# Expert columns, rank tables, last expert group and four scatters: four small moves in a fused FFT, mixture-of-experts and channel-mix kernel

**Profiler page.** The page is one execution under the profiler, slowest core; times in us unless marked ns, Lnnn a source line. Parts: engine busy times, 40 slices in busy tenths (PEclk is TensorE's granted clock), DMA queues, the critical chain, the costliest instruction groups (busy, mean ns, idle before and its releaser), DMA issues.

```text
span 1423.1 us, 25350 instructions
## 1 busy us (share of the span) xinstructions
PE 1368.5 (96%) x7940; PEld 1200.1 (84%) x7940; DVE 1142.7 (80%) x2001; ACT 876.2 (62%) x1728; POOL 247.8 (17%) x218
## 2 busy tenths in 40 slices
PE   8999898999999999999999879999999999999998
PEld 7888787989998988898998868888888888888886
DVE  4777787889888888888888578878787878888784
ACT  2665385666776766676767466656565656566563
POOL 2144536552331121111121100000000000000000
PEclk9999999999999999999999989999999999999999
DMA  8334377899767786777686223131222213131301
GB/s 245 83 97 133 123 224 236 262 334 293 262 215 236 226 276 222 248 236 227 223 281 224 76 45 60 31 59 30 51 38 38 51 30 59 30 59 30 59 15 30
DMA packets 203753, 202.67 MB, mean 142 GB/s; under 512 B 184921, under 2 KB 186823, under 8 KB 194952
## 3 DMA queue, kind: packets, MB, share of 16 engines
q1 hardware_dynamic: 193080, 176.36, 43.6%
q0 software_dynamic: 9552, 25.28, 5.1%
q10 hardware_dynamic: 1056, 0.26, 0.1%
HBM read 161.61 MB, written 41.15 MB: 142 GB/s over the span
## 4 chain that ended last, share of the span: by engine, by line
PE 80%; DVE 8%; issue 4%; DMA 3%; ACT 3%; another core or an unknown queue 1%; SPq 0%; DVEq 0%; POOL 0%; ACTq 0%; POOLq 0%
PE ps L723 54%; PE ps L843 11%; PE ps L845 5%; PE ps L791 3%; DVE we L1369 3%; DMA we_raw<-w_e 2%; PE ps L751 2%; PE ps L819 1%; PE ps L776 1%; PE ps L777 1%; DVE ht L1467 1%; ACT we L930 1%; ACT square L955 1%; DVE zu L1397 1%
## 5 line engine op out<-in xcount | busy, mean ns | idle before, releaser
L723 PE MATMUL ps<-x_split,w_split 128*128 128x512 f32 x1440 | 332.0, 390 | 12.3 <-DVE x_split L1579 12.3
L723 PEld LDWEIGHTS ps<-x_split,w_split 128*128 128x128 f32 x1440 | 271.5, 189 | 69.0 <-issue 12.6
L843 PE MATMUL ps<-we,ht 128*128 128x512 f32 x824 | 299.0, 401 | 13.1 <-DVE ht L1467 11.6
L1369 DVE TENSOR_TENSOR we<-we_raw,we 128x1024 fp32r<-128x1024 f32 x224 | 267.0, 1219 | 22.6 <-ACT we L930 20.7
L723 PE MATMUL ps<-xgt,we 128*128 128x256 f32 x2256 | 275.2, 281 | 3.0 <-issue 1.5
L723 PEld LDWEIGHTS ps<-xgt,we 128*128 128x128 f32 x2256 | 269.8, 188 | 7.0 <-issue 5.2
L723 PE MATMUL ps<-k_split,w_split 128*128 128x512 f32 x1152 | 265.0, 389 | 0.0
L723 PEld LDWEIGHTS ps<-k_split,w_split 128*128 128x128 f32 x1152 | 216.3, 188 | 44.8
L930 ACT CAST we<-we_raw 128x1024 fp32r<-128x1024 f32 x224 | 228.6, 1049 | 32.8 <-DMA we_raw<-w_e 32.8
L845 PE MATMUL ps<-we,ht 128*128 128x256 f32 x824 | 231.2, 281 | 0.0
L1108 ACT ACTIVATE relu<-ps 128x512 f32<-128x512 f32 x192 | 115.0, 599 | 166.2 <-PE ps L723 166.2
(11 more groups left out here) (175 smaller groups left out, 1416.4 us busy)
## 6 DMA issues: line engine op xcount, KB each, us to landing
we_raw<-w_e SPq DMA_DIRECT2D x56, 2048.0 KB
out<-yc SPq DMA_DIRECT2D x96, 128.0 KB, 2.7
xg<-rows SPq DMA_DIRECT2D x188, 64.0 KB
xm<-moe SPq DMA_DIRECT2D x94, 128.0 KB, 3.2
xin<-x SPq DMA_DIRECT2D x15, 768.0 KB, 8.3
rows<-tailc SPq DMA_DIRECT2D x9, 258.0 KB
moe<-yo,meta POOLq DMA_INDIRECT x103
rows<-xr,pos POOLq DMA_INDIRECT x96
```

Of the source, the lines that this page charges most:

```text
L723: ins = mm(o, a(i), b_(k), start=first_ and n == 0, stop=last_ and n == 2)
L843: mm(ps[:, 4 + j, :].rearrange("p (k d) -> p k d", k=2), ht[:, 0, f, j * P:(j + 1) * P], w2_[:, :, f, :], start=(f == 0), stop=False)
L1369: v.tensor_tensor(we[s][:, 1, c0:c0 + WQ], we_raw[s][:, c0:c0 + WQ], we[s][:, 0, c0:c0 + WQ].bitcast(F32), ALU.subtract).then_inc(w_low, 1)
```

**Old kernel.**

| what | value |
|---|---|
| time, median of 3 (lowest to highest) | 1420.03 us (1418.54 to 1422.83) |
| the profiled execution: own time, span | 1424.92 us, 1423.1 us |
| TensorE matmul busy | 1368.5 us (96%) |
| VectorE, ScalarE, GpSimd busy | 1142.7 (80%), 876.2 (62%), 247.8 (17%) us |
| chain that ended last, by engine | PE 80%, DVE 8%, issue 4%, DMA 3%, ACT 3%, unknown queue 1% |
| longest pieces of the chain from an unknown queue, in batch 3 | 4.66 us at 156.04, 4.29 us at 160.74 |
| VectorE idle before the last chunk of batch 0 (at 26.13 us) | 1.78 us |
| TensorE idle before the first feature transform of batch 0 | 2.64 us |
| ScalarE idle before its second chunk copy of batch 1 (at 59.98 us) | 1.31 us |
| GpSimd scatter instructions L1645 | 96, of about 1 us each |

**Task.**

```python
X = np.fft.fft(np.fft.fft(x, axis=1), axis=2).real      # x: 4 x 3072 x 256, float32
x = X.reshape(4 * 3072, 256)
# mixture of experts, E = 8, F = 1024: each row goes to one expert
xn, en = x / (norm(x) + 1e-6), emb / (norm(emb) + 1e-6)
logits = xn @ en.T / tau
expert_idx = argmax(logits); gate_w = softmax(logits)[expert_idx]
for e in range(8):
    mask = expert_idx == e
    out[mask] = gate_w[mask, None] * (np.maximum(x[mask] @ w1[e], 0) @ w2[e])
# channel mix, d_ff = 1024, per batch, x_prev = the row before
xk = mu_k * x + (1 - mu_k) * x_prev
xr = mu_r * x + (1 - mu_r) * x_prev
out = sigmoid(xr @ w_r) * (np.maximum(xk @ w_k, 0) ** 2 @ w_v)
```

**Patch.**

`experts_b` on VectorE runs behind the seventh chunk (c = 6) of batch 0 and not behind the eighth. `rank_tables` on ScalarE runs behind the first chunk copy of the second batch (b = 1) and not in the second to last steps of the first. The last 128 rows of the last expert block use three matmuls of 256 columns per slice, into one half bank, and ScalarE alone writes their result; a semaphore `m_last` stands for it. In the second batch every third step scatters two tiles, and in the fourth batch the odd chunks no longer do.

```diff
--- before.py
+++ after.py
@@ -373,6 +373,7 @@
         m_hs = sem("m_hs")
         m_ya = sem("m_ya")
         m_y = sem("m_y")
+        m_last = sem("m_last")
         scattered = [sem(f"scattered{n}") for n in range(2)]
         c_in = [sem(f"c_in{n}") for n in range(2)]
         c_omm = sem("c_omm")
@@ -840,6 +841,10 @@
                     for f in range(FC):
                         if j == 0 and f % 2 == 0:
                             pe.wait_ge(m_hl, at_(i) * (FC // 2) + (f // 2 + 1))
+                        if i == NB - 1 and j == HB - 1:
+                            last = mm3(ps[:, 4 + j, 0:D], lambda a: ht[:, a, f, j * P:(j + 1) * P],
+                                       lambda k: w2_[:, k, f, :], f == 0, f == FC - 1)
+                            continue
                         mm(ps[:, 4 + j, :].rearrange("p (k d) -> p k d", k=2), ht[:, 0, f, j * P:(j + 1) * P],
                            w2_[:, :, f, :], start=(f == 0), stop=False)
                         last = mm(ps[:, 4 + j, 0:D], ht[:, 1, f, j * P:(j + 1) * P], w2_[:, 0, f, :],
@@ -859,7 +864,7 @@
 
             for n in range(2):
                 pe.wait_ge(s_split[n], len(C_SPLIT_AT))
-            pe.wait_ge(m_y, ahead(NB, HB, 1))
+            pe.wait_ge(m_last, 1)
 
             def c_step(t, s):
                 pe.wait_ge(c_x0, t + 1)
@@ -964,13 +969,13 @@
                         copy(d0[c % 2].rearrange("p (g k) -> p g k", g=GC)[:, :, lo:hi],
                              ps[:, d_bank(c), 0:GC * KP].rearrange("p (g k) -> p g k", g=GC)[:, :, lo:hi]
                              ).then_inc(d0_ready, 1)
+                    if b == 1 and c == 0:
+                        rank_tables()
                     if b and c == 2:
                         total(b - 1)
                     if b and c == 6:
                         exponential(b - 1)
                 for st in range(NK + 2):
-                    if b == 0 and st == NK - 1:
-                        rank_tables()
                     if st < NK and st % 2 == 0:
                         copy_ab(act, copy, st, b).then_inc(ab_ready[0], 1)
                     k2 = st - 1
@@ -1033,7 +1038,7 @@
                     wait(act, scattered[s], scattered_ahead(i, s))
                 ins = nc.scalar.activation(yo[s][:, j, :], ps[:, 4 + j, 0:D], ACT.Copy,
                                            scale=meta_of(i, s)[:, j, 0:1])
-                ins.then_inc(m_ya, 1)
+                ins.then_inc(m_last if i == NB - 1 and j == HB - 1 else m_ya, 1)
 
             def m_step(i, s):
                 if one(i):
@@ -1400,10 +1405,10 @@
                     last.then_inc(z_done[c % 2], 1)
                     if b == 0 and c == 4:
                         experts_a()
+                    if b == 0 and c == 6:
+                        experts_b()
                     if b and c == 4:
                         norm(b - 1)
-                if b == 0:
-                    experts_b()
                 for st in range(NK + 1):
                     if st < NK and st % 2 == 1:
                         copy_ab(dve, copy, st, b).then_inc(ab_ready[1], 1)
@@ -1523,7 +1528,7 @@
                     w_low_part(second(i), s, 0)
                     w_low_part(second(i), s, 1)
                 result_v(i, s, 0)
-                if i in (LEAD - 1, NB - 1):
+                if i == LEAD - 1:
                     result_v(i, s, HB - 1)
                 if isinstance(i, int):
                     if i == 0:
@@ -1651,12 +1656,12 @@
                     for c in range(NC):
                         pool.wait_ge(d0_ready, b * (NC + 1) + c + 1)
                         scatter_row()
-                        if b == B - 1 and c % 2:
-                            scatter_row()
                 if b >= 1:
                     for k2 in range(NK - 1):
                         pool.wait_ge(eo_ready, b * NK + k2 + 1 + PRIME)
                         scatter_row()
+                        if b == 1 and k2 % 3 == 2:
+                            scatter_row()
                 pool.wait_ge(ss_done, (b + 1) * N2 + PRIME)
                 g.tensor_tensor(rinv, sumsq, half[:], ALU.pow).then_inc(r_norm, 1)
 
@@ -1664,7 +1669,10 @@
             def scatter(i, s):
                 pool.wait_ge(meta_in[ring(i)], 16 * (ring_turn(i) + 1))
                 for j in range(tokens(i) // P):
-                    pool.wait_ge(m_y, ahead(i, HB, 1) + (j + 1))
+                    if i == NB - 1 and j == HB - 1:
+                        pool.wait_ge(m_last, 1)
+                    else:
+                        pool.wait_ge(m_y, ahead(i, HB, 1) + (j + 1))
                     g.indirect_dma_start(out=moe_flat, in_=yo[s][:, j, :], in_offset=None,
                                          out_offset=bass.IndirectOffsetOnAxis(ap=meta_of(i, s)[:, j, 1:2].bitcast(I32), axis=0),
                                          bounds_check=last_result, oob_is_err=False).then_inc(scattered[s], 16)
```

**Estimate beforehand.** TensorE was taken to bound the kernel (1368.5 us busy of 1423.1). The terms 1.8 + 1.4 + 0.8 + 0.5 = 4.5 us led from 1420.0 to 1415.5 us, with a range of 1409 to 1420.

**Effect.** About level: a run takes 0.35% less time than it did.

The kernel after takes 1415.72 us in the median of 20 runs (1410.21 to 1420.49); the kernel before took 1420.36 us beside it (20 runs, 1417.61 to 1422.87). The ratio is 0.9965 with a 95% interval of 0.9956 to 0.9973: faster by 3.8 to 6.2 us. The span of the profiled execution is 1415.3 us against 1423.1 us, so this pair of profiles lies 3.2 us further apart than the medians.

A forecast was written before the change was run, and what follows sets the result against it.

The forecast's parts named there:

- Expert columns, 1.8 us for the wait: Batch 0, first feature transform: starts at 28.46 us though its input is ready at 26.67; expert copies fit earlier; gain 1.8 us.
- Expert columns, 1.4 us for the clock: Batch 0, first sequence step: 3.14 us behind the transform becomes 1.73 with some 0.9 us of idling; 1.4 us, less certain.
- the forecast's rule: Batch 0, behind the first transform: matmuls run slower after 2.6 us of idling, in quick form after some 0.9 us.
- Rank tables, 0.8 us: ScalarE spends 0.81 us before a copy TensorE waits for; in batch 1 they fall into 1.31 us idle; gain 0.8 us.
- Narrow last group, 0.5 us: Last expert group: a VectorE step of 0.48 us before the last scatter goes, TensorE pays nothing; gain 0.5 us.
- Four scatters, nothing counted: Scatters 16, 20, 20 instead of 12, 20, 24: batch 3's two ScalarE stalls over 4 us may shrink; nothing counted.
- the two column terms: Expert copies moved earlier in batch 0: 1.8 us for the wait and 1.4 us for the quick form of the matmuls.
- The prediction's way to a slower kernel: Shifted schedule brings two more stalls of 4.3 us each from the unknown queue: 1424.1 us; chance of slower 0.08.
- The two terms here that had no clock effect in them: Rank tables off ScalarE's path in batch 0, 0.8 us; VectorE step before the last scatter removed, 0.5 us.

**Why the prediction was right.**

The forecast was 1415.5 us, a gain of 4.5 us; measured were 1415.72 us and a ratio of 0.9965, 4.6 us less than the 1420.36 us of the kernel before. The main cause is time that TensorE no longer waits, or no longer runs at half clock, in batch 0: with the eight expert copies ahead of the last chunk and the rank tables out of the last steps, the stretch from the first expert-column product to the first transform of batch 1 fell from 50.91 to 46.82 us in the profiles (17.47 + 33.44 against 14.17 + 32.65). That is 4.1 us in this pair; in the mean of all profiles with and without the early columns and the moved tables it is about 3.4 us (2.6 + 0.8). Term by term:

- **Expert columns, 1.8 us for the wait** of TensorE before the first feature transform. Held: TensorE waited 1.00 us instead of 2.64, 1.64 us less, in every profile with the early columns, whatever the clock.
- **Expert columns, 1.4 us for the clock.** The forecast was that the matmuls run slowly because of 2.6 us of idling, and quickly with 0.9 us of it. It held in the profile that came with the result (first sequence step 1.73 us behind the first transform instead of 3.14), but it was mis-sized as an average, and idling is at most part of the reason. The stretch from the first expert-column product to the fifth sequence step takes 14.2 us at full clock or 17.0 us with 6.8 us at half. Of seven profiles with the early columns four had the full clock and three the low one. Of the six with the late columns and TensorE idle before the transform all had the low one, with 17.5 to 17.8 us in five and 19.5 in one. The means are 15.4 and 18.0 us, 2.6 us apart (2.3 without the one of 19.5), against 3.2 us forecast for both terms together. In seven of these thirteen profiles, three with early and four with late columns, the clock fell at 23 to 26 us while TensorE was still busy with its last chunk, before either wait, so neither wait caused that fall. In the other six the forecast's rule fits: in the two with late columns the clock was full through the wait of 2.64 us and fell just behind it (from 28.56 us in the kernel before), and in the four with early columns it did not fall in this stretch. Why it falls in the last chunk in some executions stays open; just ahead of that chunk TensorE spends 1.9 us on the expert-column products, 16 matmuls of 8 columns each, and no run changed these. Matmuls that filled the old wait, with the columns left late, settle nothing: ratio 0.9998 (0.9987 to 1.0008), with the clock low ahead of the fill in its profile and the fill some 0.6 us too long.
- **Rank tables, 0.8 us** of ScalarE ahead of a copy that TensorE waits for. Right: the stretch from the fifth sequence step of batch 0 to batch 1's first transform fell by 0.79 us with the whole change and by 0.77 us with the tables moved alone. In batch 1 they cost nothing, since ScalarE's next chunk copy still waited for TensorE.
- **Narrow last group, 0.5 us** for a VectorE step ahead of the last scatter. Right: the way from the last block's matmuls to the first one of the channel mix fell from 23.53 to 23.09 us, and to 22.98 us with this part alone. TensorE paid 0.07 us for the three narrow matmuls per slice.
- **Four scatters, nothing counted.** The net was near nothing in place, but not because scatters do nothing. In the profiles the way from the first transform of batch 2 to that of batch 3 gave 4.29 us (50.56 to 46.27), since both pauses of over 4 us in the chunks of batch 3 went, and batch 1 to batch 2 took back 3.86 us (44.13 to 47.99), with a pause of 2.7 us among the denser scatters of batch 1 and 3.4 us of half clock right behind it. On top of the other three parts the move was worth nothing in the profiles (from batch 1 to the expert stage 121.88 us without it; with it 121.80 and 121.73, and 122.61 in a kernel that differs only behind the expert blocks) and 1.5 us in the medians, with overlapping intervals. Alone on the kernel before it was worth 5.1 us (ratio 0.9961, interval 0.9947 to 0.9975). Four more scatters in batch 1 and none taken from batch 3 cost 0.70% of the time (0.51% to 0.89%), 7 to 13 us.

So the total was right with two errors of opposite sign in it, and that they nearly cancel is luck: the two column terms together were too large by 0.6 to 0.9 us, and the stretches behind batch 0, where nothing was counted, brought something too. In the profiles the way from batch 1 to the expert stage fell by 2.5 us (124.28 to 121.80), of which 2.4 us had come without the scatter move; how much of that an average execution gets is not shown. The parts do not add: alone they brought 3.5, 2.6, 0.7 and 5.1 us in the medians, 11.9 us in sum, together 4.6. The single parts were timed in another group than the whole, where the kernel before took 1424.22 us and not 1420.36, so a part of this excess may belong to the chip; no run here tells. With the rank tables moved alone, the stretch from batch 2 to batch 3 was 1.8 us shorter although nothing in it was changed.

A clock effect hangs on the pauses. In the seven profiles where TensorE idled 6.1 to 6.4 us before the first transform of batch 3, the clock was already low there and stayed low for 3.9 to 5.6 us of the steps behind it. In the seven where it idled 1.9 to 2.2 us, the clock was full at that transform; in three of them it fell for 3.4 us soon after. With no fall and no further pause the way from this transform to the expert stage took 27.5 us, with a fall of 3.4 us 29.2 us. The 2.05 us that the measured pair shows there (29.59 against 27.54) go with the half clock of the kernel before.

The prediction's way to a slower kernel, two more pauses of 4.3 us, did not come with this schedule. It was no idle fear: with four scatters added and none removed the time was 1429.72 us against 1421.22 us.

What stays open is what the pauses are. In them ScalarE, sometimes VectorE at the same moment, waits for TensorE results whose matmuls the profile shows as done some 3 to 5 us earlier (done at 157.8 and 159.6, released at 160.7 and 165.0 in the kernel before). The one in batch 1 repeats in three profiles with the same schedule (2.68, 2.65 and 2.70 us), others do not, and pauses shift when scatters or other instructions are moved. Changing only the scatters moves and removes them; that scatters cause them is not shown: adding only five idle matmuls in batch 0 also left one pause instead of two in batch 3 (4.98 us at 155.33). In the kernel before the DMA records from 156 to 166 us, where two of the pauses lie, hold nothing but scatter packets:

```profile
q0 software_dynamic: 338, 0.93, 26.0%
```

The Trainium skill, Runtime: NRT & Kernel Launch, section Instruction fetch mechanics, says that an engine's sequencer fetches its next page of code over its own DMA queue while it executes the current one. A late fetch is therefore a rival cause. This trace has no instruction packet in those 10 us; the nearest, one of 16 KB, lies at 154.9 us, 1.1 us ahead of the first pause. But the trace shows only two instruction queues (29 packets of 16 KB and 36 of 8 KB) for five engines, so a fetch that it doesn't record can't be ruled out. No experiment here took the scatters away altogether, because the expert stage waits for them, so the rival that other work causes the pauses stands.

**What to carry to other kernels.**

Put small table work of an engine into the idle time in front of its next input, not behind its last one; the profile's idle time in brackets tells whether it fits. The two terms here that had no clock effect in them came out within 0.1 us of the forecast. Treat a term that rests on TensorE's clock apart, and take it from several profiles: here the opening of one unchanged kernel took 14.2 or 17.0 us. Don't add up the gains of parts measured alone when the trace has waits that nothing explains: measure the whole change with and without the part. Where indirect scatters can be placed freely, try several placements and measure each: moving four from the second to the third batch gave another 3.6 us in the profile, while moving them within the fourth batch only shifted the pause, and no rule for a good place is shown. A wait of 12 us for a store and reload can be bridged with matmuls whose results are unused, if they last nearly to the next real one: with 1.28 us left the stage behind took 1.4 us less in the profile, with 5.0 us left the clock fell all the same. The timed runs don't resolve that gain.

**What the runs showed that was not expected.**

- The opening of the kernel after, unchanged, ran once with the granted clock at 1.00 and once at 0.51 from 24 to 31 us, with the same 1.00 us of idling before the first transform; it took 14.2 or 17.0 us. The fall came 0.7 us before that idling began. This may be part of the wider spread of this kernel's times (10.3 us from lowest to highest, 5.3 us before); its fastest runs, 1410.21 and 1410.42 us, had mean clocks of 0.994 and 0.993, its slowest, 1420.49 us, 0.988.
- Behind the last expert block TensorE idled 12 us and the clock fell to 0.50 until 824 us, over 5 us into the mix. With 34 matmuls that do nothing for the result it idled 5.0 us and still fell; with 52 it idled 1.28 us and did not. The Trainium skill, TensorE: Matmul & The Clock Gate, section Loop structure matters more than you think, says that waiting for DMA with the array idle drops the clock to half; these traces agree, with 0.50 without the fill and 1.00 with the long one. The falls in batch 0 at 23 to 26 us, with TensorE busy, are not of that kind.
- Four scatters added in batch 1 cost 8.5 us in the median (1429.72 against 1421.22 us), 3.6 us of it found in the profile, while their instructions take about 1 us each on GpSimd, which issued one per step there before.
